# Zero products in two more gaps of the opening, one scaling moved to VectorE, and the last output products ordered bank by bank

**Profiler page.** How to read it: one execution, slowest core, us unless ns; L and a number is a source line. 1 busy time by engine, 2 the same in 40 slices (tenths; PEclk the granted TensorE clock), 3 DMA queues, 4 the chain that set the end, 5 groups by cost and what they waited for, 6 DMA issues and landing times.

```text
span 469.4 us, 7810 instructions
## 1 busy us (share of the span) xinstructions
PE 462.5 (99%) x2710; PEld 408.0 (87%) x2710; DVE 320.0 (68%) x710; ACT 269.7 (57%) x571; POOL 213.0 (45%) x296
## 2 busy tenths in 40 slices
PE   8899999999999999999999999999999999999997
PEld 5678888888888999999888888888999999999995
DVE  6787677787676799899666856674566455645542
ACT  5787788887785485535645354544554445444522
POOL 6547787899463364005552255234423442244200
PEclk9899999999999999999999999999999999999999
DMA  8995333333100200022220222022043220220003
GB/s 231 283 298 147 98 101 96 91 92 99 39 7 1 89 1 1 1 89 91 89 75 16 91 89 75 16 91 89 24 160 133 89 92 0 89 91 0 1 1 135
DMA packets 14753, 38.78 MB, mean 83 GB/s; under 512 B 1896, under 2 KB 1896, under 8 KB 14712
## 3 DMA queue, kind: packets, MB, share of 16 engines
q1 hardware_dynamic: 14552, 37.88, 26.0%
q10 hardware_dynamic: 160, 0.37, 0.3%
HBM read 35.10 MB, written 3.15 MB: 81 GB/s over the span
## 4 chain that ended last, share of the span: by engine, by line
PE 94%; DVE 2%; DMA 1%; ACT 1%; issue 0%; SPq 0%; POOL 0%; DVEq 0%; POOLq 0%
PE hidden_ps L1152 24%; PE hidden_ps L991 15%; PE even_ps L1175 9%; PE side_ps L1175 9%; PE odd_ps L1175 9%; PE even_ps L1029 6%; PE odd_ps L1029 6%; PE odd_ps L974 4%; PE odd_ps L940 4%; PE even_ps L924 2%; PE side_ps L1003 2%; PE side_ps L924 2%; DMA q_raw<-q_t 1%; PE odd_ps L934 1%; PE odd_ps L970 1%
## 5 line engine op out<-in xcount | busy, mean ns | idle before, releaser
L886 POOL TENSOR_TENSOR wo_lo<-w_raw,wo_hi 128x512 fp32r<-128x512 f32 x32 | 41.4, 1315 | 169.0 <-ACT wo_hi L1426 169.0
L1438 ACT ACTIVATE act_hi<-mix_c 128x384 fp32r<-128x384 f32 x64 | 33.6, 525 | 98.1 <-DVE mix_c L1816 97.0
L713 POOL TENSOR_SCALAR probs<-probs,exp_inv 128x232 f32<-128x232 f32 (+1 forms) x92 | 45.0, 506 | 18.1 <-DVE exp_inv L1597 17.2
L1251 ACT ACTIVATE probs<-logits,low_logit 128x232 f32<-128x232 f32 (+1 forms) x96 | 44.2, 463 | 5.1 <-DVE low_logit L1583 3.4
L1816 DVE TENSOR_TENSOR mix_u<-hidden_ps,mix_p 128x384 f32<-128x384 f32 x16 | 8.9, 558 | 51.1 <-PE hidden_ps L1152 51.1
L991 PE MATMUL hidden_ps<-w_in_hi,x_hi 128*128 128x512 f32 x96 | 42.1, 438 | 0.8 <-DVE x_lo L1696 0.8
L1821 DVE TENSOR_TENSOR act_lo<-mix_c,act_hi 128x384 fp32r<-128x384 f32 x64 | 35.6, 558 | 6.8 <-ACT mix_c L1439 6.1
L991 PE MATMUL hidden_ps<-w_in_hi,x_lo 128*128 128x512 f32 x96 | 38.3, 399 | 0.0
L991 PE MATMUL hidden_ps<-w_in_lo,x_hi 128*128 128x512 f32 x96 | 38.2, 398 | 0.0
L1439 ACT ACTIVATE mix_c<-mix_c 128x384 f32<-128x384 f32 x64 | 32.5, 508 | 0.0
L1787 DVE TENSOR_TENSOR sums_lo<-w_sums,wa_hi 128x1024 fp32r<-128x1024 f32 x16 | 19.6, 1225 | 15.2 <-ACT wa_hi L1416 15.1
(11 more groups left out here) (223 smaller groups left out, 1422.6 us busy)
## 6 DMA issues: line engine op xcount, KB each, us to landing
w_raw<-w SPq DMA_DIRECT2D x16, 1024.0 KB, 4.9
k_raw<-k_t SPq DMA_DIRECT2D x23, 232.0 KB, 3.8
v_sb<-v_win SPq DMA_DIRECT2D x10, 448.0 KB
out<-out_sb SPq DMA_DIRECT2D x12, 256.0 KB, 2.0
q_raw<-q_t SPq DMA_DIRECT2D x23, 128.0 KB, 3.9
w_in_raw<-w_in SPq DMA_DIRECT2D x4, 512.0 KB, 7.0
w_out_f<-w_out SPq DMA_DIRECT2D x4, 512.0 KB, 8.3
v_sb<-v_win SPq DMA_DIRECT2D x4, 128.0 KB
```

The source lines that it names most:

```text
L713: last = nc.gpsimd.tensor_scalar(probs[p][:, e, 0:wide_of(t)], probs[p][:, e, 0:wide_of(t)], exp_inv[:, p, e:e + 1], 0.0, ALU.mult, ALU.add)
L886: nc.gpsimd.tensor_tensor(wo_lo[j % 2][:, c, :], w2_raw[j % 2][:, c, BANK:2 * BANK], wo_hi[j % 2][:, c, :].bitcast(F32), ALU.subtract).the ...
L1251: last = nc.scalar.activation(probs[p][:, e, 0:wide_of(t)], logits[b][:, e, 0:wide_of(t)], ACT.Exp, scale=-1.0, bias=low_logit[:, b, e:e + ...
L1438: nc.scalar.activation(act_hi[c][:, :], mix_c[c][:, :], ACT.Silu)
```

**Starting point.**

| what | value |
|---|---|
| median of 3 runs | 470.03 us (469.7 to 470.17) |
| profiled execution, its own time | 471.22 us |
| its span in the trace | 469.4 us |
| TensorE busy | 462.5 us (99%) |
| VectorE, ScalarE, GpSimd busy | 320.0, 269.7, 213.0 us |
| mean granted TensorE clock | 0.996 |
| TensorE busy in 24 to 150 us | 6.00 + 30.00 + 89.98 of 126 us |

**Reference program.**

```python
scores = where(keep, q @ k.T / 8 - slope * dist, -1e9)   # 2 batches, 8 heads, 768 x 768, window 96 and 8 global keys
x = softmax(scores) @ v                                  # 1536 tokens x 512
h = x @ w_in                                             # 512 -> 1024
solu = h * softmax(h)
x = layernorm(solu) * g_ln @ w_out                       # 1024 -> 512
h = x @ w2_in                                            # 512 -> 2048
out = (h * sigmoid(h)) @ w2_out                          # 2048 -> 512
```

**Change tried.** Four things change:

- The zero products read from the still unused start of `wp_hi` instead of `x_hi`, so they may also run after `x_hi` has its first value. Two are added between the values of pairs 2 and 3 of the first tile, and three between the second tile's last scores and the first hidden product.
- The probabilities of the first tile's pair 3 are scaled by VectorE, right after their reciprocal, and no longer by GpSimd.
- The last step's output products for parts 22 and 12, which both add into banks 3 to 5, go bank by bank: in each bank part 22, then part 12. VectorE makes the low part of 12 before it copies bank 1.
- In the second block VectorE makes the low parts of the second step's weights, and some of the second group's sums and low parts, after instead of before the sums that TensorE's next products wait for.

```diff
+    zeros = wp_hi[:, 0, 0:BANK]
...
-    POOL_NORMALISES = ((0, 0), (0, 2), (0, 3), (1, 1), (1, 2), (1, 3))
+    POOL_NORMALISES = ((0, 0), (0, 2), (1, 1), (1, 2), (1, 3))
+    DVE_NORMALISES = ((0, 3),)
...
+        if (t, p) in DVE_NORMALISES:
+            return first_probs_done, DVE_NORMALISES.index((t, p)) + 1
...
-            nc.gpsimd.memset(x_hi[:, 0:P].bitcast(F32), 0.0).then_inc(first_zeros_made, 1)
+            nc.gpsimd.memset(zeros[:, 0:P].bitcast(F32), 0.0).then_inc(first_zeros_made, 1)
...
             normalise(0, 2)
-            normalise(0, 3)
             split_in_high(1)
...
-            def keep_warm(n):
+            def keep_warm(n, to=warm_ps):
 
                 for _ in range(n):
-                    nc.tensor.matmul(warm_ps, x_hi[:, 0:P], x_hi[:, :], start=True, stop=True)
+                    nc.tensor.matmul(to, zeros[:, 0:P], zeros, start=True, stop=True)
...
                 values(0, 2)
+                keep_warm(2)
                 values(0, 3)
                 scores(1, 1)
+                keep_warm(3)
                 hidden(0, 0)
...
+            def use_last():
+
+                j, b = STEPS - 1, (STEPS - 1) % 2
+                pe.wait_ge(act_lo_done, act_count(j, 22))
+                pe.wait_ge(act_lo_done, act_count(j, 12))
+                for i in range(3):
+                    for c in (22, 12):
+                        chunk = c // 10 - 1
+                        for m, (a, w) in enumerate(((act_hi, wo_hi), (act_hi, wo_lo), (act_lo, wo_hi))):
+                            last = nc.tensor.matmul(out_ps[3 + i][:, :], a[c][:, i * P:(i + 1) * P], w[b][:, chunk, :],
+                                                    start=False, stop=(c == 12 and m == 2))
+                        if i == 2:
+                            last.then_inc(out_done, 1)
+                    if i < 2:
+                        last.then_inc(out_ready, 1)
...
             use(STEPS - 1, 21)
-            use(STEPS - 1, 22)
-            use(STEPS - 1, 12)
+            use_last()
...
-            nc.vector.memset(x_hi[:, P:BANK].bitcast(F32), 0.0).then_inc(zeros_made, 1)
+            nc.vector.memset(zeros[:, P:BANK].bitcast(F32), 0.0).then_inc(zeros_made, 1)
...
+            def first_normalise(p):
+
+                dve.wait_ge(inv_done, p + 1)
+                for e in range(2):
+                    last = nc.vector.tensor_scalar(probs[p][:, e, 0:P], probs[p][:, e, 0:P], exp_inv[:, p, e:e + 1], None, ALU.mult)
+                last.then_inc(first_probs_done, 1)
...
                 first_reciprocals(3)
+                first_normalise(3)
                 copy_probs_t(0, 2)
...
-            wa_raw_low(1)
             mix_project(1, 21)
             mix(0, 22)
             mix(0, "u4")
             mix(0, 21)
+            wa_raw_low(1)
+            mix(0, 12)
             wa_sums_low(1)
             low(0, 22)
             low(0, 21)
-            mix(0, 12)
...
                 low(j, 11)
+                mix(j, 22)
+                mix(j, "u4")
                 if j in X_SET_LATE:
                     x_set_low(1, X_SET_LATE[j])
                 elif j in MIX_LATE:
                     mix_x(1, MIX_LATE[j])
-                mix(j, 22)
-                mix(j, "u4")
                 mix(j, 21)
...
             mix(STEPS - 1, 12)
+            low(STEPS - 1, 12)
             copy_out(1, 1)
-            low(STEPS - 1, 12)
```

More of the change, by code:

```diff
@@ L322, in attention_then_two_blocks @@
     early_probs_done = sem("early_probs_done")
+    first_probs_done = sem("first_probs_done")
     first_zeros_made = sem("first_zeros_made")
@@ L1110, in _ @@
             for _ in range(5):
-                nc.tensor.matmul(warm_ps[:, 0:P], x_hi[:, 0:P], x_hi[:, 0:P], start=True, stop=True)
+                nc.tensor.matmul(warm_ps[:, 0:P], zeros[:, 0:P], zeros[:, 0:P], start=True, stop=True)
             pe.wait_ge(zeros_made, 1)
```

**Predicted.** The prediction took nearly the whole span to be bound by TensorE, busy 462.5 of 469.4 us. From 470.0 us it took 1.4 for the opening and 0.1 for the end: about 468.5 us, range 467.9 to 469.6.

**After the run.** About level: a run takes 0.15% more time than it did.

The changed kernel takes 470.73 us (median of 20, 470.31 to 471.26) against 470.07 us for the kernel before: a ratio of 1.0015, with a 95% interval of 1.0009 to 1.0021. It is slower by about 0.7 us, where 1.5 us faster was forecast.

The account below looks back on a forecast made before the run.

Parts of the forecast that it names:

- the moved sums: Second block: the two sums moved in VectorE's order fall where TensorE hardly waits; effect 0.
- the one place for a real slowdown: First output step: a new wait where sums come close to TensorE's needs; slower had a chance of 0.05.
- main term: Opening: added zero products fill two TensorE gaps and hold the clock up; 1.3 to 1.5 us saved.
- the products that the forecast moved from 24.28 to 22.7 us: Opening: at full clock, the fourth quarter would be asked for at about 22.7 us instead of 24.28 us.
- the scaling on VectorE: First tile, pair 3: saves nothing, since that pair's turn waits for the copy of the pair before.
- The reordering of the later steps: Second block, later output steps: covered by the claim that moved sums fall where TensorE hardly waits; 0.
- the end: Last step: the last copy still starts at about 466.30 us, only stores ahead of it are earlier; 0.1 us.

**Why the prediction was wrong.**

**The main cause: a collision of VectorE and GpSimd in the first output step, 0.96 us.** The prediction gave the moved sums no price, since they fall where TensorE hardly waits. The new order puts two low parts of weights and a sum, 1.5 us in all, between the sums of the activations and two low parts of activations. These then start at 223.23 us, when GpSimd is already in its own subtractions (from 222.68 us), and take 1.65 and 1.64 us instead of 0.55 each. They end at 226.4 us; TensorE wants the second at 225.6 us and stands for about 1 us. With this reordering alone undone the low parts ended at 222.8 us, before GpSimd began at 223.22 us, and the changed kernel took 469.77 us instead of 470.73. Alone in the kernel before, the reordering cost 0.55 us (470.62 us). With the reordering kept and GpSimd made to wait until the two low parts were done, the kernel took 469.98 us and the gap was gone. The Trainium skill, "SBUF — State Buffer", section "Who interferes with whom", says that a VectorE instruction with two SBUF inputs contends with a GpSimd instruction that reads SBUF, for ports that it calls an exclusive lock. These traces agree (1.65 us beside GpSimd, 0.55 us without, and the two engines' operations end in turns).

**The step that failed there:** the prediction set the moved sums at 0 by where they stand in TensorE's order, and did not price the low parts that slid behind them. With each operation at its usual duration the two low parts would end at 224.3 us, ahead of TensorE's need at 225.6 us, and 0 would hold; what it left out is that they last three times as long beside GpSimd. It named this step as the one place for a real slowdown, which was right, with a chance of 0.05 for slower.

**The larger miss against the forecast: the opening was read from an execution that wasn't typical.** The prediction's main term, 1.4 us, came from a stretch at half clock behind TensorE's idle time. The stretch was real, and the added products do stand in the gaps. But in 42 of 47 executions of the kernel before the mean clock is 0.999 or 1.000, and a second profile of it shows 1.00 there with the same idle time. So nothing is left to gain in the median: the products that the forecast moved from 24.28 to 22.7 us start at 22.97 us in the changed kernel, and at 22.86 us in the second profile of the kernel before. The sign stood on the page of the profile: the profiled execution took 471.22 us, 1.15 us over the median of 470.07. That is close to the 1.2 us by which TensorE was behind the changed kernel's profile at 153 us (a hidden product starts at 153.24 against 152.03 us).

**Whether the zero products remove the rare half-clock stretch is likely, not settled.** With the opening as before, 6 of 59 executions had the lower mean clock (one of them with only the reordering); with the changed opening, none of 42. If the opening made no difference, all six would fall among the 59 about once in 28 times. The products weren't tried apart from the scaling on VectorE.

**The reordering of the later steps, also priced at 0, gains about 0.3 us; this is read from traces and not isolated by a run.** One wait of TensorE in the second output step is gone. The changed kernel with the first step's order put back was 0.3 us under the kernel before in the medians (469.77 against 470.07 us, ratio 0.9992, interval 0.9984 to 1.0001), which fits that one wait; the interval just includes no difference.

**The scaling on VectorE and the end were priced about right.** The turn of that pair starts at 13.60 us, behind the copy of the pair before, and at 13.59 us in the second profile of the kernel before. From the start of the last copy to the end of the span it is 3.1 us in both, so the 0.1 us hoped for from earlier stores is not there either.

**The sum as measured:** +0.96 us from the collision and -0.3 us from the rest of the change, most of it put down to the later step, make +0.66 us (470.73 - 470.07). These are differences of three medians, so they add up whatever the rest is made of. Taken the other way round, the reordering of the first step costs 0.55 us and the rest of the change 0.1 us, because the gap also swallows the later wait. Against the forecast of 468.5 us the miss is 2.2 us: 1.4 us that the opening did not give, 0.1 us that the end did not give, 0.66 us for moves that were set at 0, and 0.07 us by which the median before lay above 470.0.

**What to carry to other kernels.**

Before a profile is mined for a gain, its execution's own time is set against the median: what lies between them may be in that execution only, as the 1.15 us were here, and a gain read from it then does not reach the median. When work is moved in VectorE's queue, look at what GpSimd does at the new time: two float32 operands from SBUF on both engines at once made a 0.55 us operation last 1.65 us. An engine with idle time can thus still be made the one that TensorE waits for.

**What the runs showed of the hardware.**

- The same kernel ran its opening at full clock in most executions and at a lower mean clock (0.996) in about one of ten, at a price of about 1 us (470.9 to 471.3 us against a median of 470.05). The one profile of such an execution has the low-clock stretch at 17 to 20.7 us; where the others have it is not shown. The program was the same in both kinds. The Trainium skill, "TensorE: Matmul & The Clock Gate", section "What's actually happening", calls the number of cold (low-clock) products at a kernel's start "run-variable". In the profile here the low clock comes later, after a stretch from 14 to 17 us that had read 1.00.
- The blocking between VectorE and GpSimd goes both ways. GpSimd's two subtractions took 3.35 us beside VectorE's low parts and 2.55 us when they had the time nearly to themselves. And VectorE's low parts of weights took 0.68 and 0.42 us at their new place, without GpSimd beside them, where they had taken 1.23 and 0.96 us beside GpSimd's sums of weights: the reordering saved 1.1 us of VectorE's time there and lost 2.1 us a few operations later.
